# One block's mean moved from layer 1 into layer 2, and the order of the prologue's key table changed

**Profile.** The page is one execution under the profiler, slowest core; times in us unless marked ns, Lnnn a source line. Parts: engine busy times, 40 slices in busy tenths (PEclk is TensorE's granted clock), DMA queues, the critical chain, the costliest instruction groups (busy, mean ns, idle before and its releaser), DMA issues.

```text
span 818.8 us, 13782 instructions
## 1 busy us (share of the span) xinstructions
PE 798.4 (98%) x5076; PEld 648.6 (79%) x5076; DVE 491.3 (60%) x815; ACT 375.3 (46%) x813; POOL 470.5 (57%) x410
## 2 busy tenths in 40 slices
PE   8899999999999999999988999999999999999997
PEld 6798987787777877788766887778888777888886
DVE  6776654555555544458875765784775586554551
ACT  4755443453443543364664443544433455434242
POOL 4634485585576665345656649766164793643635
PEclk9999999999999999999999999999999999999999
DMA  8823526526535533214032542224442342254302
GB/s 269 263 85 111 150 91 198 167 86 209 178 88 198 165 118 126 102 41 177 1 134 97 181 166 97 97 96 154 157 154 96 119 170 97 97 174 167 122 1 77
DMA packets 55427, 108.05 MB, mean 132 GB/s; under 512 B 4896, under 2 KB 40800, under 8 KB 55360
## 3 DMA queue, kind: packets, MB, share of 16 engines
q1 hardware_dynamic: 48352, 86.68, 31.4%
q10 hardware_dynamic: 7008, 20.50, 6.8%
HBM read 85.53 MB, written 20.45 MB: 129 GB/s over the span
## 4 chain that ended last, share of the span: by engine, by line
PE 83%; POOL 5%; DVE 5%; issue 4%; ACT 2%; DMA 1%; SPq 1%; DVEq 0%; POOLq 0%; ACTq 0%
PE h_b L943 8%; PE h_b L945 8%; PE h_b L944 8%; PE h_b L814 6%; PE h2y_b L814 6%; PE h_b L815 6%; PE h_b L816 5%; PE h2y_b L815 5%; PE h2y_b L816 5%; PE y_b L815 3%; PE y_b L814 3%; PE y_b L816 3%; PE at_b L777 3%; PE at_b L800 3%; POOL x L695 2%
## 5 line engine op out<-in xcount | busy, mean ns | idle before, releaser
L703 POOL TENSOR_TENSOR hl<-x,hh 128x512 fp32r<-128x512 f32 x48 | 64.0, 1334 | 53.4 <-ACT hh L1268 53.4
L814 PE MATMUL h_b<-xh,Wh 128*128 128x512 f32 (+1 forms) x246 | 92.2, 375 | 0.1
L815 PE MATMUL h_b<-xl,Wh 128*128 128x512 f32 (+1 forms) x246 | 89.2, 362 | 0.0
L816 PE MATMUL h_b<-xh,Wl 128*128 128x512 f32 (+1 forms) x246 | 88.7, 361 | 0.0
L943 PE MATMUL h_b<-XRh,Wh 128*128 128x512 f32 x200 | 79.2, 396 | 6.3 <-DVE hB L1625 3.1
L945 PE MATMUL h_b<-XRh,Wl 128*128 128x512 f32 x200 | 78.2, 391 | 0.0
L944 PE MATMUL h_b<-XRl,Wh 128*128 128x512 f32 x200 | 78.0, 390 | 0.0
L1398 DVE COPY_PREDICATED A<-mask,at_b 128x512 f32<-128x512 uint32 x46 | 34.2, 742 | 67.6 <-issue 46.6
L1023 ACT ACTIVATE A<-ident,cur 128x128 f32<-128x128 f32 x192 | 61.4, 393 | 16.9 <-DVE cur L1382 16.3
L551 POOL TENSOR_TENSOR rd<-rbuf,PR 112x256 f32<-112x256 f32 x47 | 40.2, 856 | 41.8 <-PE at_b L808 30.6
L598 POOL TENSOR_TENSOR x<-x,whi 128x768 fp32r<-128x768 f32 (+2 forms) x24 | 42.2, 1788 | 20.9 <-ACT whi L1076 20.9
(11 more groups left out here) (300 smaller groups left out, 2223.2 us busy)
## 6 DMA issues: line engine op xcount, KB each, us to landing
Wh<-mix_hi_dram SPq DMA_DIRECT2D x24, 960.0 KB, 4.7
Wl<-mix_lo_dram SPq DMA_DIRECT2D x24, 960.0 KB, 6.7
mix_hi_dram<-whi ACTq DMA_DIRECT2D x8, 960.0 KB, 4.5
kbuf<-in_kT SPq DMA_DIRECT2D x24, 256.0 KB, 3.7
rbuf<-in_rT SPq DMA_DIRECT2D x24, 256.0 KB, 4.3
knbuf<-in_k SPq DMA_DIRECT2D x24, 192.0 KB, 2.6
vbuf<-in_v SPq DMA_DIRECT2D x24, 192.0 KB, 4.9
x<-in_wA SPq DMA_DIRECT2D x6, 768.0 KB, 8.8
```

Source lines behind the costliest of these rows:

```text
L703: nc.gpsimd.tensor_tensor(slots_l[k % 3], tile(2 * u + 1, RESULTS[j][0]), slots_h[k % 3].bitcast(F32), ALU.subtract).then_inc(prod_lo, 1)
L814: nc.tensor.matmul(bank[:, 0:n], hi, xhi, start=first, stop=False)
L815: nc.tensor.matmul(bank[:, 0:n], hi, xlo, start=False, stop=False)
L816: return nc.tensor.matmul(bank[:, 0:n], lo, xhi, start=False, stop=last)
```

**Starting point.**

| | before |
|---|---|
| median of 3 runs | 823.88 us (823.26 to 825.27) |
| the profiled execution's own time | 820.53 us |
| its span in the profile | 818.8 us |
| TensorE busy | 798.4 us, 98% of the span |
| VectorE busy | 491.3 us, 60% |
| GpSimd busy | 470.5 us, 57% |
| ScalarE busy | 375.3 us, 46% |
| chain that ended last, by engine | PE 83%, POOL 5%, DVE 5%, issue 4%, ACT 2% |

**Computes.**

```python
for t in range(S):                       # B, H, S, D = 4, 8, 768, 48
    cur = einsum('bhd,bhe->bhde', u * k[t], v[t])
    y[t] = einsum('bhd,bhde->bhe', r[t], state + cur)
    state = w * state + einsum('bhd,bhe->bhde', k[t], v[t])
x = y as (3072, 384)
h = maximum(maximum(x @ w1, x @ w2), x @ w3)      # 384 -> 768
x = h @ w_out
xn = x / sqrt(mean(x * x, axis=-1) + 1e-6) * rms_g
out = (silu(xn @ w_gate) * (xn @ w_val)) @ w_out2 # 384 -> 1536 -> 384
```

**Patch.** The mean of block 4 is no longer computed among the hidden products of the last layer-1 group but in layer 2's half unit 1, behind product `p15`, and that of block 5 moves from `p14` to `p7`. The low parts of both sums are made on GpSimd instead of VectorE, and both roots follow one another in one stretch of ScalarE. In half unit 1 GpSimd makes the second product ahead of the first low part, and the second low part behind all six products; the last four low parts of the kernel are made on VectorE. Some mixed tokens move to other places of the order. In the prologue the key table (`PKw`, its transposition, `PKn`, `scale_k`) goes ahead of the second chunk's current term (`first_current(1)`, `sum_first(1)`, `take_current(1)`) on VectorE, TensorE, ScalarE and GpSimd.

```diff
432.56 1.28 POOL L703 TENSOR_TENSOR hl<-x,hh 128x512 fp32r<-128x512 f32 x1 [0.38 <-ACT hh L1268] -80,7 +80,7 432.56 1.28 POOL L703 TENSOR_TENSOR hl<-x,hh 128x512 fp32r<-128x512 f32 x1 [0.38 <-ACT hh L1268]
 PLACES += [((0, "w1"), (1, "w1"), (1, "w3"), (2, "w3"), (3, "w1"), (3, "w3"), (4, "w1"), (4, "out"))] * 4
 
 
-MEANS = {(1, "w2"): 0, (1, "out"): 1, (3, "w2"): 2, (4, "w2"): 3, (5, "w2"): 4}
+MEANS = {(1, "w2"): 0, (1, "out"): 1, (3, "w2"): 2, (4, "w2"): 3}
 
 
 def slots(g):
432.56 1.28 POOL L703 TENSOR_TENSOR hl<-x,hh 128x512 fp32r<-128x512 f32 x1 [0.38 <-ACT hh L1268] -166,12 +166,12 432.56 1.28 POOL L703 TENSOR_TENSOR hl<-x,hh 128x512 fp32r<-128x512 f32 x1 [0.38 <-ACT hh L1268]
     return len(SUM_OPS[s]) * s + SUM_OPS[s].index(op) + 1
 
 
-HI_AT = {6: {"p15": (0,), "p3": (1,), "p10": (2, 3)},
+HI_AT = {6: {"p15": (0,), "p3": (1,), "p13": (2, 3)},
          7: {"p1": (4,), "p8": (5, 6), "p12": (7, 8), "p14": (9, 10)},
          0: {"p3": (11,), "p12": (12, 13), "p7": (14,)}}
 LO_AT = {6: {"p3": (0,), "p7": (1,), "p14": (2,), "p11": (3,)},
-         7: {"p3": (4,), "p12": (5,), "p7": (6,), "p14": (7,), "p11": (8,), "p9": (9,)},
-         0: {"p15": (10,), "p8": (11,), "p12": (12,), "p7": (13,), "p14": (14,)}}
+         7: {"p3": (4,), "p12": (5,), "p7": (6,), "p14": (7,), "p9": (8,)},
+         0: {"p15": (9,), "p3": (10,), "p8": (11,), "p12": (12,), "p7": (13,), "p14": (14,)}}
 FIRST_HI = {"p3": (13, 14)}
 FIRST_LO = {"p15": (10,)}
 LATE = 11
432.56 1.28 POOL L703 TENSOR_TENSOR hl<-x,hh 128x512 fp32r<-128x512 f32 x1 [0.38 <-ACT hh L1268] -567,10 +567,10 432.56 1.28 POOL L703 TENSOR_TENSOR hl<-x,hh 128x512 fp32r<-128x512 f32 x1 [0.38 <-ACT hh L1268]
             pool.wait_ge(tables, 1)
             pool.wait_ge(r_prepped, 1)
             prep_r(1)
+            prep_r(2)
             scale_k(0)
-            prep_r(2)
+            scale_k(1)
             prep_r(3)
-            scale_k(1)
             pool.wait_ge(u_loaded, 16)
             current(SIZES[0])
             def sum_mixes(n):
432.56 1.28 POOL L703 TENSOR_TENSOR hl<-x,hh 128x512 fp32r<-128x512 f32 x1 [0.38 <-ACT hh L1268] -703,6 +703,10 432.56 1.28 POOL L703 TENSOR_TENSOR hl<-x,hh 128x512 fp32r<-128x512 f32 x1 [0.38 <-ACT hh L1268]
                 nc.gpsimd.tensor_tensor(slots_l[k % 3], tile(2 * u + 1, RESULTS[j][0]), slots_h[k % 3].bitcast(F32),
                                         ALU.subtract).then_inc(prod_lo, 1)
 
+            def sum_low(b):
+                pool.wait_ge(ss_hi, b + 1)
+                nc.gpsimd.tensor_tensor(ssl, rms[:, b % 4, :], ssh.bitcast(F32), ALU.subtract).then_inc(ss_lo, 1)
+
             for b in range(4):
                 add_squares(b, 0)
                 add_squares(b, 1)
432.56 1.28 POOL L703 TENSOR_TENSOR hl<-x,hh 128x512 fp32r<-128x512 f32 x1 [0.38 <-ACT hh L1268] -713,6 +717,7 432.56 1.28 POOL L703 TENSOR_TENSOR hl<-x,hh 128x512 fp32r<-128x512 f32 x1 [0.38 <-ACT hh L1268]
                 token_sum(0, op)
             for name in OPENING[LATE:]:
                 low_tokens(0, name)
+            sum_low(NG2 - 2)
             for n in range(UNITS):
                 s, i = divmod(n, HALF)
                 u = n // 2
432.56 1.28 POOL L703 TENSOR_TENSOR hl<-x,hh 128x512 fp32r<-128x512 f32 x1 [0.38 <-ACT hh L1268] -736,30 +741,28 432.56 1.28 POOL L703 TENSOR_TENSOR hl<-x,hh 128x512 fp32r<-128x512 f32 x1 [0.38 <-ACT hh L1268]
                     if i == 7 and not last:
                         for op in ("p5", "p3", "p12"):
                             token_sum(s + 1, op)
+                    if n == 1:
+                        sum_low(NG2 - 1)
                     if n < F2 // 2:
                         low_out(n)
                     product(n, 0)
-                    if n == 1:
-                        product_low(u, 0)
                     if i == 7 and not last:
                         token_sum(s + 1, "p4")
                     product(n, 1)
-                    if n > 1:
-                        product_low(u, 0)
+                    product_low(u, 0)
                     if i == 5 and not last:
                         token_sum(s + 1, "p15")
                     product(n, 2)
-                    if i < 7:
+                    late = n == 1 or i == 7 and not last
+                    if not late:
                         product_low(u, 1)
                     product(n, 3)
                     product(n, 4)
                     product(n, 5)
-                    if i == 7:
+                    if late:
                         product_low(u, 1)
-                        if not last:
-                            token_sum(s + 1, "p14")
-            for j in range(2, 6):
-                product_low(UNITS // 2 - 1, j)
+                    if i == 7 and not last:
+                        token_sum(s + 1, "p14")
 
 
         @block.tensor
432.56 1.28 POOL L703 TENSOR_TENSOR hl<-x,hh 128x512 fp32r<-128x512 f32 x1 [0.38 <-ACT hh L1268] -911,13 +914,13 432.56 1.28 POOL L703 TENSOR_TENSOR hl<-x,hh 128x512 fp32r<-128x512 f32 x1 [0.38 <-ACT hh L1268]
             sum_first(0)
             keep_warm(h2y_b[:, 0], 2)
             scores(0, FIRST[0], 3)
-            sum_first(1)
             pe.wait_ge(consts_ready, 2)
             pe.wait_ge(pkw_ready, 1)
             for p in range(NPAIR):
                 last = nc.tensor.transpose(y_b[2][:, p * P:p * P + R], PKw[0:R, p // 2, p % 2, :], ident[0:R, 0:R])
             last.then_inc(transposed, 1)
             scores(1, FIRST[1], 3)
+            sum_first(1)
             for q in range(Q0):
                 if 2 <= q + 1 < Q0:
                     scores(q + 1, FIRST[(q + 1) % 3], 3)
432.56 1.28 POOL L703 TENSOR_TENSOR hl<-x,hh 128x512 fp32r<-128x512 f32 x1 [0.38 <-ACT hh L1268] -974,8 +977,8 432.56 1.28 POOL L703 TENSOR_TENSOR hl<-x,hh 128x512 fp32r<-128x512 f32 x1 [0.38 <-ACT hh L1268]
                     mixed_product(n, name)
                     if n == 0 and name == "p3":
                         project(NG - 1, F1 - 1)
-                    if n == 1 and name == "p14":
-                        mean_square(NG2 - 1)
+                    if n == 1 and name in ("p15", "p7"):
+                        mean_square(NG2 - 2 if name == "p15" else NG2 - 1)
                     if n >= 2:
                         for _ in range(FILL.get(name, 0)):
                             project2(at)
432.56 1.28 POOL L703 TENSOR_TENSOR hl<-x,hh 128x512 fp32r<-128x512 f32 x1 [0.38 <-ACT hh L1268] -1194,15 +1197,16 432.56 1.28 POOL L703 TENSOR_TENSOR hl<-x,hh 128x512 fp32r<-128x512 f32 x1 [0.38 <-ACT hh L1268]
             act.wait_ge(consts_ready, 1)
             take_current(0)
             diagonal(0)
-            diagonal(1)
-            take_current(1)
             act.wait_ge(transposed, 1)
             nc.scalar.copy(PKn[:, :, 0:R], y_b[2][:, :].rearrange("t (p e) -> t p e", p=NPAIR)[:, :, 0:R]
                            ).then_inc(pkn_ready, 1)
+            diagonal(1)
+            take_current(1)
             diagonal(2)
-            diagonal(3)
             for q in range(Q0):
                 take_y(q, FIRST[q % 3])
+                if q == 0:
+                    diagonal(3)
                 if q == Q0 - 2:
                     move_p3(act, 0, HOLES[3:])
             for c in range(KC):
432.56 1.28 POOL L703 TENSOR_TENSOR hl<-x,hh 128x512 fp32r<-128x512 f32 x1 [0.38 <-ACT hh L1268] -1238,7 +1242,7 432.56 1.28 POOL L703 TENSOR_TENSOR hl<-x,hh 128x512 fp32r<-128x512 f32 x1 [0.38 <-ACT hh L1268]
                         act.wait_ge(gv_stored, 64 * HALF)
                         sum_high(0)
                 if part == "out":
-                    if f in (2, 3, 4):
+                    if f in (2, 3):
                         sum_high(f)
                     if f in (3, 4):
                         root(f - 1)
432.56 1.28 POOL L703 TENSOR_TENSOR hl<-x,hh 128x512 fp32r<-128x512 f32 x1 [0.38 <-ACT hh L1268] -1251,7 +1255,6 432.56 1.28 POOL L703 TENSOR_TENSOR hl<-x,hh 128x512 fp32r<-128x512 f32 x1 [0.38 <-ACT hh L1268]
                     if f == 5:
                         for name in OPENING[11:13]:
                             high_tokens(0, name)
-                        root(4)
                         load_silu()
 
             group(NG - 1, tail)
432.56 1.28 POOL L703 TENSOR_TENSOR hl<-x,hh 128x512 fp32r<-128x512 f32 x1 [0.38 <-ACT hh L1268] -1337,8 +1340,8 432.56 1.28 POOL L703 TENSOR_TENSOR hl<-x,hh 128x512 fp32r<-128x512 f32 x1 [0.38 <-ACT hh L1268]
                     else:
                         if name == "p15":
                             product_high(u - 1, 5)
-                        if name == "p6":
-                            for j in (3, 4, 5):
+                        if name == ("p12" if n == 1 else "p6"):
+                            for j in (3, 4, 5) if n > 1 else (3, 4):
                                 silu(n - 1, j)
                         if name == "p3" and s > 0 and i == 1:
                             stage_out(s - 1, 1)
```

(37 more changed lines are left out.)

**Estimate beforehand.** The prediction took TensorE, busy 98% of the span, as the limit, so only its gaps count: 1.9 + 2.6 + 0.8 + 0.6 = 5.9 us off 823.9 gives 818.0 us, range 815.5 to 821.8 us.

**After the run.** Faster: a run takes 1.5% less time than it did.

| | before | after |
|---|---|---|
| median, first comparison (4 runs each) | 824.18 us (823.26 to 825.27) | 811.59 us (810.78 to 814.81) |
| ratio, 95% interval | | 0.9854 (0.9823 to 0.9885) |
| median, second comparison, beside the experiments (7 and 4 runs) | 822.08 us (820.33 to 823.88) | 811.51 us (810.56 to 814.59) |
| ratio, 95% interval | | 0.9877 (0.9851 to 0.9904) |
| the profiled execution's own time | 820.53 us | 810.78 us |

A forecast was written before the change was run, and what follows sets the result against it.

The forecast's parts named there:

- The step that failed: Whole kernel: TensorE, busy 98% of the span, is the limit, so only gaps in its row count; 5.9 us off.
- the other two terms: Line 1625's wait in layer 2, credited 2.6 us, and the last four low parts moved to VectorE, credited 0.6 us.
- The danger named: ScalarE's long stretch holds the first low part; line 1625 waits 3 us more, nothing else saved, about 827 us; slower 0.03.
- The largest wait: Layer 2: TensorE's 3.1 us wait for VectorE's subtraction on line 1625; the releasing product ends 2.7 us sooner, 2.6 us credited.
- the reason given second: Half unit 1: a 1.28 us low part between GpSimd's products held the product that releases line 1625.
- the late start, named first: Half unit 1: GpSimd's products began late, as VectorE was 1.46 us in the low part of block 5's sum.
- The end: Last four low parts, 1.28 us each, go from GpSimd to VectorE; half of a 1.1 us wait credited, 0.6 us.
- Block 4's mean: Last layer-1 group: TensorE waited 1.5 us there; both means cost 1.9 us, all taken off by moving into layer 2.
- The prologue: GpSimd waited 3.39 us for the key table, TensorE 0.59 us for scaled keys; table over a microsecond sooner, 0.8 us credited.

The follow-up runs named there:

- the means' part alone: Kernel before with block 4's mean in layer 2, sums' low parts on GpSimd, half unit 1's new order and three moved gates: 817.11 us, ratio 0.9944.

**Why the direction was right and the size wrong.**

**What made the kernel faster.** TensorE sets the end, and the change took idle time of TensorE away in four places of layer 2, and with the longest of them a stretch at half the clock. Between the two profiled executions, 9.7 us apart, the same matmuls start sooner by 1.7 us across half unit 1, where block 5's mean stands; by 2.3 us across the wait for VectorE's subtraction at the start of half unit 2; by 1.6 us in the 4 us behind that wait; by 3.1 us across the rest of layer 2; and by 1.5 us at the end. The prologue and layer 1 give nothing.

**The step that failed.** The forecast said that only the gaps in TensorE's row count and that the change acts on a few of them. It gave no term to the mixed tokens' places (3.1 us), to the clock (1.6 us) and to half unit 1 beyond the wait for block 5's mean, and no reason why; and 1.9 and 0.8 us of its 5.9 us, for layer 1 and the prologue, came to nothing. The direction was right by the other two terms. That the sum is not further off is luck, as the two errors go opposite ways. The danger named, ScalarE's stretch of roots and table loads holding GpSimd's first low part, did not come: that low part ran from 427.65 us without a wait of GpSimd ahead of it.

**The largest wait: right, and for the reason given second.** The forecast took 2.6 us off the 3.1 us wait at half unit 2, for the late start of GpSimd's products and for a low part between them; 2.3 us came. With nothing changed but GpSimd's order of products and low parts the wait fell from 3.1 to 0.7 us, and the kernel took 817.96 us where the kernel before took 821.56. The order is the cause; the late start, named first, is not needed for it.

**Not in the sum: the clock.** In the kernel before the granted clock was 0.50 (1.2 GHz) from 438 to 441 us, just behind that wait, and the window counts 8 matmuls where 15 fit at full clock. With 12 matmuls of ones put into the gap, which leave the wait as long as it was, the clock stayed at 1.00, the matmuls behind came 1.6 us sooner, and the kernel took 820.41 us against 821.56. The Trainium skill, page "TensorE: Matmul & The Clock Gate", section "What's actually happening", says that a monitor sets the clock by how busy TensorE has been; the trace agrees, with 0.50 at the end of the 3.1 us wait in four traces of four and 1.00 in the six where the wait is short or filled. At the low clock TensorE is busy, so that counting gaps alone leaves this out; the page's row of clock digits showed 9 throughout, and only a table of narrow windows shows the 0.50.

**Not in the sum: the mixed tokens' places.** The forecast doesn't name them, so they stood in it at nothing. They take 3.1 us off the rest of layer 2. In the kernel before ScalarE stood 1.99 and 0.64 us for GpSimd's sums of the next tokens, with the copy that frees a bank for TensorE behind them, and VectorE's last read of a half unit stood behind a low part in the same way; each cost TensorE 0.6 to 0.7 us of wait and about 0.3 us around it, twice in the kernel, 4.0 us together, of which new waits of 0.4 us take 1 us back. With only these places and the last low parts changed the kernel took 817.93 us against 821.56. The list of TensorE's waits had them all, as the rows for the copy of `p7` and the read of `p9` (1.2 and 1.4 us); the tables in the diff that move exactly these two were not held against them.

**Not in the sum: half unit 1.** Of the 1.7 us, 0.8 us lie at 420.5 us, ahead of block 5's mean. There TensorE waited in the kernel before for the bank that ScalarE's copy on line 1308 frees, and that copy stood behind three gate functions (line 1274):

```profile
PE h_b L943 <- ACT x L1308: 0.7, 1, 0.7
```

```profile
418.32 1.16 ACT L1274 ACTIVATE hB<-hB 128x512 f32<-128x512 f32 x2
419.37 0.62 ACT L1274 ACTIVATE xraw<-xraw 128x512 f32<-128x512 f32 x1
419.89 0.57 ACT L1308 COPY x<-h_b 128x512 f32<-128x512 f32 x1
```

In the kernel after the gates come later and the copy a microsecond sooner, with no wait of TensorE behind it:

```profile
418.91 0.59 ACT L1311 COPY x<-h_b 128x512 f32<-128x512 f32 x1
```

The wait is in the traces of all kernels that keep the gates' place and of none that moves them; no run moved the gates alone. The other 0.9 us lie around block 5's mean, from 424 to 426 us, where TensorE had waited 0.4 us for VectorE's low part.

**The end: mis-sized.** Half of a 1.1 us wait was credited, 0.6 us; 1.5 us came. The 1.1 us wait is gone whole, as a last low part takes 0.69 us on VectorE instead of 1.29 us on GpSimd. One of the four in the kernel before, and in the kernel after:

```profile
808.34 1.29 POOL L703 TENSOR_TENSOR hl<-x,hh 128x512 fp32r<-128x512 f32 x1 [0.70 <-ACT hh L1268]
```

```profile
796.52 0.69 DVE L1686 TENSOR_TENSOR hl<-x,hh 128x512 fp32r<-128x512 f32 x1 [1.13 <-ACT hh L1271]
```

This step was right in kind and too small.

**Block 4's mean: wrong.** The forecast took 1.9 us off layer 1, and TensorE did come 1.8 us sooner there, at 398 us. By 410 us all of it was gone, and at 417 us it is 0.4 us late, with the two matmuls of that mean done anew in layer 2. There TensorE runs up to the chain that makes layer 2's first tokens, GpSimd's sums, ScalarE's high parts and the low parts on VectorE and GpSimd, which ends when it did before. In the kernel before, around 409 us:

```profile
407.63 1.30 POOL L688 TENSOR_TENSOR XRl<-XRl_sum,XRh 128x512 fp32r<-128x512 f32 x1
...
408.85 0.69 DVE L1628 TENSOR_TENSOR hB<-hA,hB 128x512 f32<-128x512 f32 x1 [0.83 <-ACT hA L1302]
...
410.29 0.47 PE L943 MATMUL h_b<-XRh,Wh 128*128 128x512 f32 x1 [0.28 <-DVE xraw L1637]
```

and in the kernel after:

```profile
407.71 1.29 POOL L688 TENSOR_TENSOR XRl<-XRl_sum,XRh 128x512 fp32r<-128x512 f32 x1
...
407.95 1.60 DVE L1634 TENSOR_TENSOR hB<-hA,hB 128x512 f32<-128x512 f32 x1 [0.72 <-ACT hA L1305]
...
410.29 0.47 PE L946 MATMUL h_b<-XRh,Wh 128*128 128x512 f32 x1 [1.04 <-DVE xraw L1643]
```

GpSimd's low parts start within 0.1 us of where they did. VectorE begins its addition 0.9 us sooner, but it then takes 1.60 us instead of 0.69, beside GpSimd's low part, and ends at 409.55 against 409.54, in both traces 0.6 us behind the end of that low part. TensorE's matmul behind it starts at 410.29 in both, with a wait of 1.04 us in place of 0.28. The traces of the means' part alone and of the whole change repeated show the same, with 0.1 us kept at 417 us. That this chain holds TensorE is read from the traces; no run shortened it.

**The prologue: wrong.** The forecast credited 0.8 us for the sooner key table. The matmul on the scaled keys came 1.1 us sooner, but 0.6 us of it were left at 23 us, where TensorE waits for attention's rows to arrive by DMA (1.6 us, before 0.8), and 0.1 us at 30 us. Alone the new order measured 821.98 us against 821.97, and the whole change without it 810.83 us against 811.51. The interval of the first is 1.3 us either way and would hide 0.8 us; that the lead is gone by 30 us is read from the matmuls.

**The sum.** In the profiles' stretches the forecast was 1.9 + 2.6 + 0.8 + 0.6; the runs showed 0 + 2.3 + 0 + 1.5, and beside these 1.7 for half unit 1, 1.6 for the clock and 3.1 for the mixed tokens: 10.2 us from 417 us on. The profiles lie 9.7 us apart, as the kernel after was 0.4 us late at 417 us. Block 5's mean had 0.4 of the forecast's 1.9 us. Half unit 1 gave its 1.7 us with the means' part alone too, and 0 us where only GpSimd's order was changed.

**What stays open.** The first comparison gave 12.6 us, the second 10.6, the profiles 9.7. The ten traces differ by whether and how long the clock is at 0.50 in the first 40 us: 3.4 to 10.2 us in five of them, with either order of the prologue, and not at all in the two compared above. The first hidden matmuls come up to 2.3 us later with it and stay so to the end. What decides it was not found: neither the new order nor six matmuls of ones in the prologue's gaps (823.31 us against 821.97) kept it off. Whether it makes the difference between the timed gains and the profiles' is not shown.

**What to carry to other kernels.**

Where one engine sets the end, list its waits one by one and hold every changed line of a diff, its tables of order too, against the instruction that releases each; a change called one of order can be the largest term. Price a wait of TensorE with the granted clock of the few us behind it, from narrow windows. And ask of every wait removed which chain TensorE meets next: 1.8 us gained ahead of a chain that ends when it did came to nothing.

**What the runs showed of the hardware that was not expected.**

- A wait of 3.1 us of TensorE, between two stretches in which it was fully busy, brought about 3.4 us at half the clock in each of four traces, from 0.6 us before its end to 0.5 us behind it on, at a cost of 1.3 to 1.6 us, up to half of the wait again; with the wait filled by matmuls the clock stayed at 1.00. Matmuls of 512 columns then start 0.43 us apart instead of 0.23.
- A full row of busy time does not tell the clock: it was 0.65 and 0.50 in windows of the prologue in which TensorE was busy for 2.00 of 2 us, behind one at 1.00 in which it was busy for 1.24.
- VectorE's addition of two operands in SBUF took 1.60 us while a GpSimd subtraction ran and 0.69 us without it. The Trainium skill, page "GPSIMD Engine Reference", section "Specifications", says that GpSimd shares its SBUF interfaces with VectorE and contends with VectorE instructions that have two SBUF inputs; the trace agrees, with 0.9 us for this instruction.
